# One attention and MoE kernel: loads in another order, zero fill later, statistics spread over steps, the dense path first on TensorE

**Trace summary.** The page is one execution under the profiler, slowest core; times in us unless marked ns, Lnnn a source line. Parts: engine busy times, 40 slices in busy tenths (PEclk is TensorE's granted clock), DMA queues, the critical chain, the costliest instruction groups (busy, mean ns, idle before and its releaser), DMA issues.

```text
span 849.1 us, 11388 instructions
## 1 busy us (share of the span) xinstructions
PE 803.9 (95%) x4058; PEld 634.0 (75%) x4058; DVE 377.9 (45%) x688; ACT 332.1 (39%) x603; POOL 228.9 (27%) x428
## 2 busy tenths in 40 slices
PE   6979996999999999999999979999999999999993
PEld 4646664888778887788888757888888888888882
DVE  5654677454263331633335551445334263544221
ACT  4654773343325123251124541445344254444220
POOL 4444751000000120000500353333333333433330
PEclk9997996999999999999999998999999999999997
DMA  9774710331010000010213461364437264744221
GB/s 197 183 224 97 143 36 28 107 121 47 0 38 13 1 1 1 1 51 0 63 49 100 138 195 35 91 181 142 130 78 192 44 182 127 193 116 98 42 38 17
DMA packets 75809, 75.13 MB, mean 88 GB/s; under 512 B 45742, under 2 KB 53422, under 8 KB 75760
## 3 DMA queue, kind: packets, MB, share of 16 engines
q1 hardware_dynamic: 68352, 61.64, 25.0%
q0 software_dynamic: 7408, 12.88, 8.8%
HBM read 60.22 MB, written 14.28 MB: 88 GB/s over the span
## 4 chain that ended last, share of the span: by engine, by line
PE 86%; issue 3%; DMA 3%; DVE 3%; ACT 1%; SPq 1%; POOL 1%; POOLq 0%; ACTq 0%
PE banks L464 24%; PE banks L953 16%; PE banks L488 11%; PE banks L918 9%; PE banks L933 8%; PE banks L1382 3%; PE banks L1414 3%; PE banks L1394 2%; PE banks L1354 2%; PE banks L1378 1%; PE banks L908 1%; DMA rawk<-in_k_dram 1%; PE banks L929 1%; PE banks L947 1%; PE banks L506 1%
## 5 line engine op out<-in xcount | busy, mean ns | idle before, releaser
L464 PE MATMUL banks<-XN,W_mid 128*128 128x512 f32 x552 | 135.3, 397 | 0.0
L953 PE MATMUL banks<-W_mid,XN 128*128 128x512 f32 x406 | 128.3, 404 | 0.0
L464 PEld LDWEIGHTS banks<-XN,W_mid 128*128 128x128 f32 x552 | 103.6, 188 | 25.5 <-issue 1.0
L366 POOL DMA_INDIRECT slots<-entry,slot_x x24 | 25.0, 1042 | 268.7 <-DVE slot_x L764 262.3
L1026 DVE TENSOR_TENSOR XN<-banks,XN 128x512 fp32r<-128x512 f32 x56 | 38.7, 692 | 121.4 <-ACT XN L987 121.3
L953 PEld LDWEIGHTS banks<-W_mid,XN 128*128 128x128 f32 x406 | 74.4, 188 | 13.5
L464 PE MATMUL banks<-XN,W 128*128 128x512 f32 x288 | 75.0, 418 | 3.3 <-issue 3.3
L953 PE MATMUL banks<-W,XN 128*128 128x512 f32 x240 | 77.1, 392 | 0.0
L984 ACT ACTIVATE act_b<-banks 128x512 f32<-128x512 f32 x56 | 33.5, 599 | 110.1 <-PE banks L918 88.3
L464 PEld LDWEIGHTS banks<-XN,W 128*128 128x128 f32 x288 | 57.8, 202 | 17.4 <-issue 3.5
L1301 POOL TENSOR_TENSOR prob<-prob,rinv 128x512 f32<-128x512 f32 (+1 forms) x48 | 46.6, 970 | 64.3 <-DVE rinv L1558 64.3
(11 more groups left out here) (194 smaller groups left out, 1367.9 us busy)
## 6 DMA issues: line engine op xcount, KB each, us to landing
stage<-in_moe_w_dram SPq DMA_DIRECT2D x64, 512.0 KB
rawq<-in_q_dram SPq DMA_DIRECT2D x16, 192.0 KB, 4.4
rawk<-in_k_dram SPq DMA_DIRECT2D x16, 192.0 KB, 4.9
rawv<-in_v_dram SPq DMA_DIRECT2D x16, 192.0 KB, 3.1
out_dram<-xT SPq DMA_DIRECT2D x1, 3072.0 KB, 11.2
moe_rows<-xT SPq DMA_DIRECT2D x12, 256.0 KB, 2.6
stage<-in_moe_w_gate_dram SPq DMA_DIRECT2D x4, 512.0 KB
stage<-in_moe_w_val_dram SPq DMA_DIRECT2D x4, 512.0 KB
```

The costliest lines, as they stand in the source:

```text
L464: last = nc.tensor.matmul(bank[b0 + n % 2][:], up_weight(kind, hw, k, c), xn[:, hx, k, :], start=(m == 0 and k == 0), stop=(m == 2 and k = ...
L953: last = nc.tensor.matmul(bank[5][:], he[:, hh, k, :], w2_part(e, hw, k), start=(q == 1), stop=(q == 24))
```

**Starting point.**

- timed runs: 845.22 us, median of 3 (843.75 to 845.76)
- profiled execution: 850.96 us, span 849.1 us
- mean granted TensorE clock: 0.963
- TensorE busy: 803.9 us, 95%
- VectorE, ScalarE, GpSimd busy: 45%, 39%, 27%
- bytes moved: 75.13 MB, 88 GB/s

**Reference program.**

```python
# attention: 2 batches, 8 heads, 768 positions, head size 64, n_global 8, n_local 96
scores = scale * np.matmul(q, k.transpose(0, 1, 3, 2))
keep = is_global | is_local           # key < n_global, or 0 <= row - key < n_local
bias = -slopes[:, None, None] * dist[None, :, :]
a = softmax(where(keep, scores + bias, -1e9)); x = np.matmul(a, v)      # -> 1536 x 512
# dense MoE layer (d_ff 1536)
xn = x / rms * rms_g
g = xn @ w_gate
x = (g * (1 / (1 + np.exp(-g))) * (xn @ w_val)) @ w_out
# 8 experts, two for each token (d_ff 1024)
noisy_logits = x @ w_gate2 + np.log1p(np.exp(x @ w_noise)) * noise
out[mask] += top2_w[mask, k, None] * (np.maximum(x[mask] @ w1[e], 0) @ w2[e])
```

**Change tried.** Five things are changed.

1. **Loads by need.** The queries and keys of pair m+1 are issued ahead of the values of pair m. The five early weight pieces come in the turn of pair 1.
2. **Zero fill.** Its zeros lie in tiles of their own (`zlist`, `zrow`) instead of in a part of `xT`, it is issued in the turn of pair 4 behind weight piece 5, and what waited for it before writing `xT` no longer does.
3. **Statistics.** RMS is UB - 18 = 30. The square is made in two halves, `sum_squares` and `newton` are cut in two, and the operations are spread over the steps to 46. Nine copies of turned probabilities go from VectorE to ScalarE (`COPY_ACT`). `norm_high` stands in steps 43 and 44 and `norm_low` in steps 45 and 46, where both stood behind the last steps.
4. **Tables.** ScalarE loads one table set with logarithm and exponential ahead of the flag, and again ahead of `rsqrt` in groups 1 and 2.
5. **Start and TensorE's program.** VectorE writes the flag ahead of the operations on positions. TensorE's program has the dense path ahead of the banded one.

```diff
-        RMS = UB - 12
+        RMS = UB - 18
+        COPY_ACT = (31, 32, 34, 36, 37, 38, 39, 40, 41)
@@ squares, rsqrt
-            nc.scalar.activation(mean_bufs(g)[0], xT[:, :, g * GN:(g + 1) * GN], ACT.Square).then_inc(sems["sq"], 1)
+            c = slice(2 * half, 2 * half + 2)
+            nc.scalar.activation(mean_bufs(g)[0][:, c], xT[:, c, g * GN:(g + 1) * GN], ACT.Square).then_inc(sems["sq"], 1)
...
+            if g >= 1:
+                nc.scalar.preload_act_table_set("natural_log_exp_and_others")
@@ SyncE
-            for m in range(PAIRS):
+            def load_queries_keys(m):
...
+            def load_values(m):
...
+            load_queries_keys(0)
+            load_values(0)
+            for m in range(PAIRS):
+                if m + 1 < PAIRS:
+                    load_queries_keys(m + 1)
+                if m >= 1:
+                    load_values(m)
+                shifted_values(m)
+                if m == 1:
+                    for i in range(5):
+                        sp.dma_start(piece_in(i), piece_src(i)).then_inc(sems["early"], 16)
+                    sp_early(sp)
                 if m == 4:
 
                     sp.wait_ge(sems["earlyL"], 1)
                     sp.dma_start(piece_in(5), piece_src(5)).then_inc(sems["early"], 16)
+                    sp_zero(sp)
@@ TensorE
             limits = is_banded(pe)
+            with pe.If(limits == 0):
+                pe_dense(pe)
             with pe.If(limits == 1):
...
+                        if w == RMS + 6:
+                            pe.wait_ge(sems["va"], 1)
                         prep(m + 1, i)
...
                     if w == RMS + 4:
-                        pe.wait_ge(s_prepA, PAIRS * ROUNDS)
+                        pe.wait_ge(s_prepA, ROUNDS * (m + 2))
                         rms(pe, 0)
...
-            with pe.If(limits == 0):
-                pe_dense(pe)
@@ ScalarE
+            nc.scalar.preload_act_table_set("natural_log_exp_and_others")
+            act.wait_ge(s_ident, 2)
+            nc.scalar.activation(ident_r[:], ident[:], ACT.Copy).then_inc(s_identr, 1)
             limits = is_banded(act)
...
+                    if w - 1 in COPY_ACT:
+                        copy_turned(w - 1)
...
-                    if w == RMS:
-                        squares(act, 0)
-                    if w == RMS + 5:
+                    if w in (RMS, RMS + 1):
+                        squares(act, 0, w - RMS)
+                    if w == RMS + 6:
                         rsqrt(act, 0)
-                    if w == UB - 1:
+                    if w == RMS + 13:
                         act.wait_ge(s_prepT, ROUNDS * PAIRS)
                         norm_high(act, 0, 0)
-                norm_high(act, 0, 1)
+                    if w == RMS + 14:
+                        norm_high(act, 0, 1)
@@ VectorE
-            dve.wait_ge(s_pos, 7)
-            link(nc.vector.tensor_scalar(dist, rel, 0.0, float(FAR), ALU.is_lt, ALU.mult))
-            link(nc.vector.tensor_tensor(rel, rel, dist, ALU.add))
             dve.wait_ge(s_lim, 32)
...
             nc.vector.tensor_copy(banded[:], fits[:]).then_inc(sems["banded"], 1)
+            dve.wait_ge(s_pos, 7)
+            link(nc.vector.tensor_scalar(dist, rel, 0.0, float(FAR), ALU.is_lt, ALU.mult))
+            link(nc.vector.tensor_tensor(rel, rel, dist, ALU.add))
...
-                    if w >= 1:
+                    if w >= 1 and w - 1 not in COPY_ACT:
                         copy_turned(w - 1)
...
-                    if w == RMS + 1:
-                        sum_squares(dve, 0)
+                    if w == RMS + 2:
+                        sum_half(dve, 0)
+                    if w == RMS + 3:
+                        sum_squares(dve, 0)
                     if w == RMS + 5:
                         mean(dve, 0)
-                    if w == RMS + 6:
-                        newton(dve, 0)
-                    if w == RMS + 6:
-                        scale_rows(dve, 0, (0,))
-                    if w == RMS + 7:
-                        scale_rows(dve, 0, (1, 2))
-                    if w == RMS + 8:
-                        scale_rows(dve, 0, (3,))
+                    if w == RMS + 7:
+                        newton_error(dve, 0)
+                    if w == RMS + 8:
+                        newton(dve, 0)
+                    if w >= RMS + 9 and w < RMS + 9 + KC:
+                        scale_rows(dve, 0, (w - RMS - 9,))
+                    if w in (RMS + 15, RMS + 16):
+                        norm_low(dve, 0, w - RMS - 15)
                 copy_turned(UB - 1)
-                norm_low(dve, 0, 0)
-                norm_low(dve, 0, 1)
```

More of the change, by code:

```diff
@@ L379, in mean_bank, with squares, sum_half @@
             return bank[7 if g == 0 else 0]
-        def squares(act, g):
-            if g == 0:
-                act.wait_ge(sems["earlyL"], 5)
+        def squares(act, g, half):
+            if g == 0 and half == 0:
+                act.wait_ge(sems["earlyL"], 3)
                 act.wait_ge(sems["xdone"], 1)
-            nc.scalar.activation(mean_bufs(g)[0], xT[:, :, g * GN:(g + 1) * GN], ACT.Square).then_inc(sems["sq"], 1)
+            c = slice(2 * half, 2 * half + 2)
+            nc.scalar.activation(mean_bufs(g)[0][:, c], xT[:, c, g * GN:(g + 1) * GN], ACT.Square).then_inc(sems["sq"], 1)
+        def sum_half(dve, g):
+            sq = mean_bufs(g)[0]
+            dve.wait_ge(sems["sq"], 2 * (g + 1))
+            nc.vector.tensor_tensor(sq[:, 0:2], sq[:, 0:2], sq[:, 2:4], ALU.add).then_inc(sems["half"], 1)
         def sum_squares(dve, g):
             sq = mean_bufs(g)[0]
-            dve.wait_ge(sems["sq"], g + 1)
-            nc.vector.tensor_tensor(sq[:, 0:2], sq[:, 0:2], sq[:, 2:4], ALU.add).then_inc(sems["half"], 1)
             dve.wait_ge(sems["half"], g + 1)
@@ L413, in rsqrt, with newton_error @@
             nc.scalar.activation(rstd, rstd, ACT.Exp, scale=-0.5).then_inc(sems["rs0"], 1)
-        def newton(dve, g):
+        def newton_error(dve, g):
             sq, mean_sq, rstd = mean_bufs(g)
@@ L422, in newton @@
             nc.vector.tensor_tensor(s, s, mean_sq, ALU.mult).then_inc(sems["newton"], 1)
+        def newton(dve, g):
+            sq, mean_sq, rstd = mean_bufs(g)
+            s = sq[:, 0]
             dve.wait_ge(sems["newton"], 4 * g + 2)
@@ L627, in act_moe @@
                         act.wait_ge(sems["wL"], NP1 - 6)
-                        squares(act, g + 1)
+                        squares(act, g + 1, 0)
+                        squares(act, g + 1, 1)
                     if c == 8 and g + 1 < NG:
@@ L1061, in attention_moe_kernel, with turned_copied @@
         FAR = 1 << 14
-        RMS = UB - 12
+        RMS = UB - 18
+        COPY_ACT = (31, 32, 34, 36, 37, 38, 39, 40, 41)
+        def turned_copied(w):
+            on_act = sum(1 for x in COPY_ACT if x <= w)
+            return (s_ptA, on_act) if w in COPY_ACT else (s_ptD, w + 1 - on_act)
         EARLY = {13: 0, 17: 1, 21: 2, 25: 3, 29: 4, 33: 5}
@@ L1160, in act_dense @@
             early_high(act, 5)
-            squares(act, 0)
+            squares(act, 0, 0)
+            squares(act, 0, 1)
             rsqrt(act, 0)
@@ L1241, in _ @@
                             .then_inc(s_qk[a], 16)
-                if m >= 1:
-                    shifted_values(m - 1)
-                if m == 2:
-                    for i in range(5):
-                        sp.dma_start(piece_in(i), piece_src(i)).then_inc(sems["early"], 16)
-                    sp_early(sp)
+            def load_values(m):
+                b, hp, a = m // HP, m % HP, m % 2
                 if m >= 2:
@@ L1564, in copy_turned @@
                         dve.wait_ge(s_pv, w - 1)
-                    nc.vector.tensor_copy(pT[:, w % 2, 0:n], bank[4 + w % 2][:, 0:n]).then_inc(s_pt, 1)
+                    nc.vector.tensor_copy(pT[:, w % 2, 0:n], bank[4 + w % 2][:, 0:n]).then_inc(s_ptD, 1)
                 def out_odd(g):
```

73 lines of the change are left out of this document (35 added, 38 removed).

**Predicted.** TensorE's chain was taken as the bound, broken by a late load of keys, then waits and slow clock. 10.4 + 5.1 + 3.0 - 2.0 + 2.5 = 19.0 us, from the 845.22 median to 826.2 us; range 821 to 834.

**Outcome.** Run time went down by 1.4%.

The changed kernel takes 834.63 us, median of 4 runs (829.53 to 835.59), beside 844.83 us for the kernel before; the ratio is 0.9856, with an interval of 0.9826 to 0.9885. That is 12 us faster by the ratio, where 19 were forecast. A later comparison, with bounds asserted on the loaded tile counts in both kernels (the first two experiments), gives 0.9816 (0.9783 to 0.9848), 15.6 us. The median of 834.63 us is 8.4 us above the prediction's 826.2 and 0.6 us above the upper end of its range (821 to 834). Put on the 845.22 us that the prediction started from, the ratio gives 833.1 us, inside the range and near its upper end.

The account below looks back on a forecast made before the run.

Parts of the forecast that it names:

- The loads: Attention, pair 4: the new order of loads and later zero fill remove the hole at the late keys; gain 10.4 us.
- The end of attention: Last pair's preparation to last attention matmul: spread statistics remove waits and slow clock; 3 of 8.2 us stay, gain 5.1.
- 1 us on steps 30 to 41: End of attention: waits left where ScalarE, 92% busy, makes steps 31 and 33 too long; 1 us.
- 2 us on the low halves: Last three steps: copies of steps 45 and 46 queue behind the low halves on VectorE, TensorE waits; 2 us.
- Rival 1: ScalarE becomes the bound at the end of attention; gain there 1.5 instead of 5.1, total 12.9, 832.3 us; chance 0.20.
- The two jumps: TensorE's jump over the dense path moves from attention's end to program start: gain 3.0 there, loss 2.0 at the start.
- The upper bound of 5.8 us: Program start: largest loss from the jump, if a fetch takes as long as the 7.34 us late load.
- +1.0 us: Sum for both jumps of TensorE, the gain at the end of attention less the loss at the start.
- Rival 3: The jump isn't the cause of the 3.29 us gap behind attention; gain 18.0, 827.2 us; chance 0.06.
- The clock behind attention: First 48 matmuls of the dense MoE: without a hole ahead they start at full clock; gain 2.5 us, or nothing.
- From the profile to the median: Whole kernel: the timed median was 5.7 us below the profiled execution; the same difference was taken from the forecast.
- Tables in later groups: Groups 1 and 2: one early table load replaces two late ones; TensorE's chain runs without a break, so nothing gained.

Follow-up runs that it names:

- the first two experiments: Kernel before and changed kernel, each with bounds asserted on the loaded tile counts; against the kernel before 0.9984 and 0.9816.
- the second: Profile of the kernel before with bounds asserted on the loaded tile counts; span 842.9 us, not 849.1, ratio 0.9984 to the kernel before.
- the two parts alone: Bounded kernel before with only the new order of loads and the zero fill from tiles of its own; 0.9913 of the kernel before.
- bounded: The kernel before with bounds asserted on the tile counts that each engine loads; 0.9984 of the kernel before.
- zero fill alone: Bounded kernel before with the zero fill moved behind weight piece 5, loads in their old order; 1.0006 of the kernel before.
- statistics alone: Bounded kernel before with only statistics spread, copies moved, tables and sooner flag; old loads, dense path behind; 0.9934 of the kernel before.
- dense path first alone: Bounded kernel before with only the dense path ahead of the banded one in TensorE's program; 1.0014 of the kernel before.

**Why the prediction was right in its sign and too large.**

**The loads: right, with less to spare than forecast.** 10.4 us were forecast; the hole is 10.46 us in the profile that was read and 9.9 in the second, and nothing of it is left or comes back at pair 6. In the timed runs the two parts alone are worth 6.0 us of that, with an interval of some 3 us to either side. The fill was forecast at 58 us and was issued at 67.8, because it stands behind the shifted copy of the values (`va`), which first waits for the values of pair 4 to land (65.3); the keys of pair 6 came 4 us early and not 10. One reading of the prediction is off, without a consequence: the page has the low slices in the fourth and the seventh place, not in the third.

**The end of attention: right in its sum.** 5.1 forecast; 4.4 against the first profile (46.24 to 41.87), 5.1 against the second. I left 3 us of waits in it; 3.9 stay (43.2 from the preparation of step 30 to the end, less the 39.3 of TensorE's own work there, the sum of squares included), and mostly not where I put them. I laid 1 us on steps 30 to 41. There, from turning to turning, step 33 is 0.5 us longer than before and step 39 is 1.4 us longer; ahead of the latter the chain passes the exponential and newton's operations in front of the maxima (from 104.96 us). I laid 2 us on the low halves in front of the copies of steps 45 and 46; taking these copies away changed nothing. ScalarE was forecast at 92% from step 30 to 41 and was busy 22.3 of 28.5 us there, 78%; it was not the bound: without its nine copies the end came 0.7 us later. Rival 1 fell. What does bind the tail, only the chain tells (the low halves, two maxima and copies on VectorE in turn); no run has isolated it.

**The two jumps: the failed term.** The step "the jump starts at 6.1 and, at 3.3 us, ends at 9.4" and the 2.0 us behind it. TensorE was ready at 11.98, so the start lost 4.4 us. The branch began at 6.47 and took 5.3 us instead of 3.3. Two things were wrong: the gap at the end of attention under-reads the jump, by 0.5 us in the profile that was read (3.29 of 3.76 us), and the loads beside it add 1.6. The later flag (5.77, not 5.5) and the steps before and behind the branch make up the rest. The upper bound of 5.8 us that I set from the late load held. The gain at the end was 2.5 to 3.3 (3.0 forecast, and no 0.3 us for the short branch). For the whole edit I wrote +1.0 us; the two pairs of kernels that differ in it alone say 0.8 us faster and 2.5 us slower, both inside their intervals. Rival 3, that the jump is not the cause of the gap, is refuted three times: the gap goes whenever the jump goes. The two branch times that the Trainium skill (Advanced Engine Details and Errata, Control Flow Timing) gives, about 51 and 108 ns, don't price this jump, which took 3.4 us or more in every trace. What the Trainium skill says under Instruction fetch mechanics of its page Runtime: NRT & Kernel Launch, that a taken branch whose target lies outside the fetched window has to wait for a fetch, agrees with these rows.

**The clock behind attention: right in kind.** 2.5 us forecast; 2.3 against the first profile, 1.5 against the second.

**From the profile to the median: the second failed step.** I took the 5.7 us by which the profiled execution was slower than the timed ones off both kernels. That is right only for a loss that the change leaves alone. The second profile of before is 6.2 us shorter than the first. Of these, 2.6 us lie in the slow start (to step 6) and 2.2 in the MoE, which the change doesn't touch. But 0.6 lie at the hole, 0.8 in the gap ahead of the MoE and 0.8 in the clock behind it (the end of attention is 0.75 longer, the other way). The change removes hole and gap, so I counted 2.2 us as gain that a usual execution doesn't have to lose.

The first pair of profiles hides this. The terms above give 10.5 + 4.4 + 3.4 - 4.4 + 2.3 = 16.1 us up to the down projection (rounding aside), and the 2.6 us by which the changed kernel's start happened to be faster make it 18.7. Against the second profile, where both kernels had the fast start, the same terms are 9.9 + 5.1 + 2.5 - 4.5 + 1.5 = 14.5 us. This is near the 15.6 (12.9 to 18.4) of the timed runs. With the first comparison's 12.2 us (9.7 to 14.7) the two intervals overlap from 12.9 to 14.7. So of the 19.0 us some 2.4 were lost to the jump at the start, and some 2 to terms read from a slow execution.

**Tables in later groups:** nothing was forecast there, and no run has isolated them.

**What to carry to other kernels.**

Before a sum is made from a profile, look at how its execution stands to the timed ones, and ask which of its stretches hold the difference: slow-clock stretches behind a standstill vary from run to run and should be counted by a range, not at the value of one profile. A long piece of code that is not run costs its jump wherever it stands on the path; at the start, beside the first loads, it cost more than at the end, and behind the last work of the engine that jumps it cost nothing that shows here. And a transfer that fills the queues for 11 us is cheap only in a place behind which nothing is needed for longer than it takes, with the time that the issuing queue itself is held up added.

**What the runs showed of the hardware.**

- Behind the same standstill, in the same program, TensorE stayed at half clock for 13.6 us in one execution (first profile of before) and 10.2 in the other (bounded). In three kernels that differ from it in parts and have such a hole it was some 10, some 10 and 6.8 us (zero fill alone, statistics alone, dense path first alone). From the first matmul to the turning of step 0 it was 7.6 to 8.1 us in nine kernels of the table and 9.6 to 10.2 in four; the durations of the transposes show the clock (0.84 to 0.90 us for three, then 0.55). The clock column reads 1.00 through this slow start, so there it can't be trusted; the durations can.
- The MoE has the same work in all kernels, and its time from the first down projection to the end went from 685.6 to 691.7 us. It sets how well a comparison of single profiles can be read.
- The jump over the dense path held TensorE's sequencer 3.4 to 3.8 us at the end of attention, 3.65 at the start without loads, and 5.3 to 5.5 with loads of 0.2 MB in the queues. The idle time that TensorE's own rows show for it (2.5 to 3.3 us at the end of attention) is shorter.
- Directly behind the 3 MB fill SyncE needed 10.8 us to issue four loads of 0.2 MB, and 3.4 us for the four of the pair before, and the last of the four landed 15 to 17 us after the fill was issued.
